# Keeping the third result and two blocks of each group in PSUM, moving x differences and v's low halves to VectorE, and tile 0's sums to SyncE's queue

## The edit

- `EARLY_SETS` = 8 sets (0 to 7) are made in tile 0 by POOL; before, 6 were, and the other four in groups 1 to 8 of pair 1 (now sets 8 and 9, in groups 1 to 4). The first stream loads now wait for the stores of sets 6 and 7, before for those of 4 and 5.
- In tile 0 SP issues the loads of raw blocks and the stores of sums; before, POOL did.
- c21 is written over P4 in its PSUM bank. In the wide groups the blocks of k = 0 and k = 2 are also written over P2 and P4 and are cast and split from there. So PE's P6 and P7 of the group after wait for `unit_lo[0]` and `unit_lo[2]`; before, for `first_read` and `c21_ready`. In the gated groups P7 waits for `unit_made[0]`.
- In a wide group DVE's `next_x` and `low_block(p, i, 2)` now come at the group's end, and ACT's cast of block 2 too.
- The four differences of x and the low halves of v, before on POOL, are on DVE.

```diff
-    WIDE_SETS = UP2
-    GATED_SETS = GV
+    EARLY_SETS = 8
...
+        def block_at(i, k):
+
+            if i >= G and k in (0, 2):
+                return part_bank(i, P2 if k == 0 else P4)
+            return act[:, curve_slot(i, k), :]
+
...
         def load_raw(eng, c):
+
+            if c < 2:
+                eng.wait_ge(bank_full, before(0, ("value", 2 * c + 1)) + 1)
+                eng.wait_ge(plain_stored[c], SET_DMAS)
+            elif c < EARLY_SETS:
+                eng.wait_ge(sums_stored[c - 2], SET_DMAS)
             raw = sums_raw(c).rearrange("p (j q n) -> p j q n", j=2, q=4)
             for q in range(4):
-                eng.dma_start(raw[:, :, q, :], quarter_of(c, q)).then_inc(
-                    (raw_loaded if c < GV else raw_wide_loaded)[c % 2], 16)
+                eng.dma_start(raw[:, :, q, :], quarter_of(c, q)).then_inc(raw_loaded[c % 2], 16)
 
         block = ctx.enter_context(nc.Block())
 
...
             store_plain(0)
+            load_raw(sp, 0)
             sp.wait_ge(unit_ready, RAW_UNITS)
             load_v(2, TILE)
+            store_plain(1)
+            load_raw(sp, 1)
             load_block(7)
-            store_plain(1)
             store_plain(2)
             load_block(8)
             store_plain(3)
             load_block(9)
             store_plain(4)
+            store_sums(0)
             load_block(10)
+            load_raw(sp, 2)
             store_plain(5)
+            store_sums(1)
             load_block(11)
+            load_raw(sp, 3)
             load_block(12)
             store_plain(6)
+            store_sums(2)
             load_block(13)
+            load_raw(sp, 4)
             load_block(14)
             store_plain(7)
+            store_sums(3)
+            load_raw(sp, 5)
+            store_sums(4)
             load_block(15)
+            load_raw(sp, 6)
             load_block(16)
             store_plain(8)
+            store_sums(5)
+            load_raw(sp, 7)
+            store_sums(6)
             store_plain(9)
+            store_sums(7)
 
             for c in range(GV, SETS):
                 sp.wait_ge(plain_stored[c], SET_DMAS)
             sp.wait_ge(bank_full, BANKS)
-            load_raw(sp, GV)
-            load_raw(sp, GV + 1)
+            sp.wait_ge(combined_ready, EARLY_SETS)
+            load_raw(sp, EARLY_SETS)
+            load_raw(sp, EARLY_SETS + 1)
             for p in range(1, PAIRS + 1):
                 sp.wait_ge(xop_lo, PARTS * p)
                 load_v(2 * p + 1, TILE if p < PAIRS else SHORT)
                 if p == 1:
                     store_tile(0, 0, out_rows, out_turned, 0)
-                    store_sums(GV)
-                    sp.wait_ge(sums_stored[GV], SET_DMAS)
-                    load_raw(sp, GV + 2)
+                    store_sums(EARLY_SETS)
...
-            def free_raw(c):
-                if c < 2:
-                    pool.wait_ge(bank_full, before(0, ("value", 2 * c + 1)) + 1)
-                    pool.wait_ge(plain_stored[c], SET_DMAS)
-                else:
-                    pool.wait_ge(sums_stored[c - 2], SET_DMAS)
-
             def load_group(p, i):
...
-            free_raw(0)
-            load_raw(pool, 0)
-            for c in range(GV):
-                if c == 0:
-                    free_raw(1)
-                    load_raw(pool, 1)
+            for c in range(EARLY_SETS):
                 add_sums(c)
-                if 0 < c < GV - 1:
-                    free_raw(c + 1)
-                    load_raw(pool, c + 1)
                 split_sums(c)
-                pool.wait_ge(combined_ready, c + 1)
...
-            def split_v(t, width):
-                hi, lo = (vt2_hi, vt2_lo) if t % 2 == 0 else (vt_hi, vt_lo)
-                pool.wait_ge(vt_hi_ready, t - 1)
-                nc.gpsimd.tensor_tensor(lo[:, :, 0:width], vt[:, :, 0:width], f32(hi[:, :, 0:width]),
-                                        ALU.subtract).then_inc(vt_ready, 1)
-
...
-                        c = GV + (i - 1) // 2
+                    if p == 1 and 0 < i <= 2 * (SETS - EARLY_SETS):
+                        c = EARLY_SETS + (i - 1) // 2
...
-                    if i == V_LOW_AT[0]:
-                        split_v(2 * p + 1, TILE if p < PAIRS else SHORT)
-                    if i == V_LOW_AT[1] and p < PAIRS:
-                        split_v(2 * p + 2, TILE)
...
-                        if g == 4 and p < PAIRS:
-                            pool.wait_ge(xs_ready, 4 * p + 4)
-                            nc.gpsimd.tensor_tensor(x_t1, xt2[:, 0, :], xt[:, 0, :], ALU.subtract).then_inc(x_diff, 1)
-                            nc.gpsimd.tensor_tensor(x_t3, xt2[:, 1, :], xt2[:, 0, :], ALU.subtract).then_inc(x_diff, 1)
-                        if g == 5 and p < PAIRS:
-                            pool.wait_ge(x_diff, 4 * p + 1)
-                            nc.gpsimd.tensor_tensor(x_t2, xt2[:, 1, :], x_t1, ALU.subtract).then_inc(x_diff, 1)
-                            pool.wait_ge(x_diff, 4 * p + 3)
-                            nc.gpsimd.tensor_tensor(x_t4, xt[:, 1, :], x_t2, ALU.subtract).then_inc(x_diff, 1)
...
-                nc.scalar.copy(h_hi[:, unit_slot(i, k), :], act[:, curve_slot(i, k), :]).then_inc(unit_hi[k], 1)
+                nc.scalar.copy(h_hi[:, unit_slot(i, k), :], block_at(i, k)).then_inc(unit_hi[k], 1)
...
                         act_e.wait_ge(c21_ready, n)
-                        curve(p, i, 2, ACT.Tanh, c21)
+                        curve(p, i, 2, ACT.Tanh, part_bank(i, P4))
                         act_e.wait_ge(c12_ready, n)
                         curve(p, i, 1, ACT.Tanh, c12)
+                        cast_block(p, i, 2)
...
-                nc.vector.tensor_tensor(h_lo[:, slot, :], act[:, curve_slot(i, k), :], f32(h_hi[:, slot, :]),
+                nc.vector.tensor_tensor(h_lo[:, slot, :], block_at(i, k), f32(h_hi[:, slot, :]),
                                         ALU.subtract).then_inc(unit_lo[k], 1)
...
-                nc.vector.tensor_tensor(c21, u_sum[i % 2], part_bank(i, P4), ALU.add).then_inc(c21_ready, 1)
+                nc.vector.tensor_tensor(part_bank(i, P4), u_sum[i % 2], part_bank(i, P4), ALU.add).then_inc(c21_ready, 1)
...
                 if g == 5:
+                    dve.wait_ge(xs_ready, 4 * p + 4)
+                    nc.vector.tensor_tensor(x_t1, xt2[:, 0, :], xt[:, 0, :], ALU.subtract).then_inc(x_diff, 1)
+                    nc.vector.tensor_tensor(x_t3, xt2[:, 1, :], xt2[:, 0, :], ALU.subtract).then_inc(x_diff, 1)
                     low_operand(p, (B11,))
+                    dve.wait_ge(x_diff, 4 * p + 1)
+                    nc.vector.tensor_tensor(x_t2, xt2[:, 1, :], x_t1, ALU.subtract).then_inc(x_diff, 1)
                 if g == 6:
+                    dve.wait_ge(x_diff, 4 * p + 3)
+                    nc.vector.tensor_tensor(x_t4, xt[:, 1, :], x_t2, ALU.subtract).then_inc(x_diff, 1)
                     low_operand(p, (T1, B21))
                 if g == 7:
...
                         low_block(p, i - 1, 1)
+                        if i == V_LOW_AT[0]:
+                            split_pair_v(2 * p + 1, TILE if p < PAIRS else SHORT)
+                        if i == V_LOW_AT[1] and p < PAIRS:
+                            split_pair_v(2 * p + 2, TILE)
                     elif i == G:
                         turn(p)
                     else:
                         add_u(p, i)
-                        low_block(p, i - 1, 2)
                         add_t(p, i)
                         low_block(p, i - 1, 1)
-                        if p < PAIRS:
-                            next_x(p, i - G)
-                        else:
-                            last_x(i - G)
 
                     slot = act[:, curve_slot(i, 0), :]
                     if i >= G:
                         dve.wait_ge(curve_ready[0], unit_count(p, i, 0))
                         dve.wait_ge(product_done, products(p, i, P2))
-                        nc.vector.tensor_tensor(slot, part_bank(i, P2), slot, ALU.subtract).then_inc(first_read, 1)
+                        nc.vector.tensor_tensor(part_bank(i, P2), part_bank(i, P2), slot,
+                                                ALU.subtract).then_inc(first_read, 1)
...
                         low_block(p, i, 0)
                         dve.wait_ge(curve_ready[2], unit_count(p, i, 2))
                         dve.wait_ge(c21_ready, group_base(p) + i + 1)
-                        nc.vector.tensor_tensor(act[:, 2, :], c21, act[:, 2, :], ALU.subtract).then_inc(unit_made[2], 1)
+                        nc.vector.tensor_tensor(part_bank(i, P4), part_bank(i, P4), act[:, 2, :],
+                                                ALU.subtract).then_inc(unit_made[2], 1)
+                        if p < PAIRS:
+                            next_x(p, i - G)
+                        else:
+                            last_x(i - G)
+                        low_block(p, i, 2)
...
```

(67 more changed lines are left out.)

3 lines of the change are left out of this document (removed).

## What the kernel has to compute

```python
# q, k, v: (1, 6016, 256) f32; two feed-forward layers, 1536 gated and 2048 tanh units
qn = q / (norm(q, axis=1) + 1e-6);  kn = k / (norm(k, axis=1) + 1e-6)
a = softmax(kn.transpose(0, 2, 1) @ qn / tau)         # 256 x 256
x = (v @ a).reshape(6016, 256)
xn = x / sqrt(mean(x * x, -1) + 1e-6) * rms_g
y = (silu(xn @ w_gate) * (xn @ w_val)) @ w_out        # 256 -> 1536 -> 256
h = y @ moe2_w_in                                     # 256 -> 2048
out = (h - tanh(h)) @ moe2_w_out                      # 2048 -> 256
```

## Baseline

| | before |
|---|---|
| median of 3 runs | 1240.96 us (1239.03 to 1242.14) |
| profiled execution, its own time | 1239.94 us |
| span in the profile | 1238.1 us |
| PE busy | 1142.4 us, 92% |
| DVE busy | 929.4 us, 75% |
| POOL busy | 653.7 us, 53% |
| ACT busy | 637.0 us, 51% |
| idle of PE ahead of products with x_ops (L2027) | 26.6 us, 22.8 of it "issue" |
| idle ahead of products with y_ops (L2027) | 15.7 us, 11.6 of it on DVE y_ops L1768 |
| idle ahead of down blocks to y_acc, to out_acc (L2009) | 18.3 and 16.7 us; 10.3 of it on POOL h_lo L884 |
| DVE h_lo L1717, POOL w_in L899, mean | 863 ns, 1551 ns |
| chain that ended last | PE 57%, DVE 19%, issue 8%, POOL 8%, ACT 6%, DMA 2% |

### Profiler output for the unedited kernel

The page is one execution under the profiler, slowest core; times in us unless marked ns, Lnnn a source line. Parts: engine busy times, 40 slices in busy tenths (PEclk is TensorE's granted clock), DMA queues, the critical chain, the costliest instruction groups (busy, mean ns, idle before and its releaser), DMA issues.

```text
span 1238.1 us, 15417 instructions
## 1 busy us (share of the span) xinstructions
PE 1142.4 (92%) x5018; PEld 917.5 (74%) x5018; DVE 929.4 (75%) x1280; ACT 637.0 (51%) x1081; POOL 653.7 (53%) x544
## 2 busy tenths in 40 slices
PE   9998828979899999998999998999999999899999
PEld 8877616757676877676877676787777688677898
DVE  6888925857878777887777787877688777777766
ACT  8855603435665445664444666444565544565322
POOL 4637765862566454466455357545357545356410
PEclk9999968989999999999999999999999999999999
DMA  9677556652223654223653322654222453332462
GB/s 375 211 242 262 183 162 193 187 201 102 103 102 92 164 153 137 73 98 102 154 153 136 103 73 98 151 152 140 102 102 69 132 153 136 104 124 89 125 170 84
DMA packets 135360, 176.12 MB, mean 142 GB/s; under 512 B 92400, under 2 KB 106864, under 8 KB 122480
## 3 DMA queue, kind: packets, MB, share of 16 engines
q0 software_dynamic: 20160, 124.79, 30.4%
q1 hardware_dynamic: 114688, 49.83, 14.6%
q10 hardware_dynamic: 432, 0.52, 0.1%
HBM read 147.98 MB, written 27.13 MB: 141 GB/s over the span
## 4 chain that ended last, share of the span: by engine, by line
PE 57%; DVE 19%; issue 8%; POOL 8%; ACT 6%; DMA 2%; SPq 0%; ACTq 0%; DVEq 0%; POOLq 0%
PE ring L2027 23%; PE out_acc L2009 9%; PE y_acc L2009 9%; PE ring L2112 6%; DVE h_lo L1717 3%; POOL w_in L899 2%; DVE act L1883 2%; PE y_acc L1940 2%; PE y_acc L2146 2%; DVE w_in L1733 2%; DVE x_ops L1634 2%; PE ring L2043 1%; POOL h_lo L884 1%; DVE w_in L1743 1%; DVE w_in L1728 1%
## 5 line engine op out<-in xcount | busy, mean ns | idle before, releaser
L2027 PE MATMUL ring<-x_ops,stream 128*128 128x512 f32 x1260 | 311.0, 393 | 26.6 <-issue 22.8
L2027 PEld LDWEIGHTS ring<-x_ops,stream 128*128 128x128 f32 x1260 | 238.3, 190 | 81.1 <-issue 23.5
L899 POOL TENSOR_TENSOR w_in<-w_in 128x512 f32<-128x512 f32 x100 | 155.1, 1551 | 243.0 <-DVE w_in L1728 242.6
L1717 DVE TENSOR_TENSOR h_lo<-act,h_hi 128x512 fp32r<-128x512 f32 x240 | 207.2, 863 | 67.9 <-ACT h_hi L1170 67.1
L2027 PE MATMUL ring<-y_ops,stream 128*128 128x512 f32 x840 | 216.3, 398 | 15.7 <-DVE y_ops L1768 11.6
L1156 ACT ACTIVATE act<-w_in 128x512 f32<-128x512 f32 x180 | 112.5, 633 | 220.7 <-POOL h_lo L884 119.3
L2009 PE MATMUL y_acc<-h_hi,wd 128*128 128x512 f32 x560 | 197.7, 400 | 18.3 <-DVE h_lo L1717 18.3
L1170 ACT CAST h_hi<-act 128x512 fp32r<-128x512 f32 x280 | 170.1, 622 | 82.2 <-DVE act L1872 41.9
L2009 PE MATMUL out_acc<-h_hi,wd 128*128 128x512 f32 x560 | 192.8, 394 | 16.7 <-POOL h_lo L884 10.3
L2027 PEld LDWEIGHTS ring<-y_ops,stream 128*128 128x128 f32 x840 | 154.9, 189 | 65.9 <-issue 21.2
L2009 PEld LDWEIGHTS y_acc<-h_hi,wd 128*128 128x128 f32 x560 | 105.2, 188 | 56.5 <-DVE h_lo L1717 33.8
(11 more groups left out here) (289 smaller groups left out, 1871.1 us busy)
## 6 DMA issues: line engine op xcount, KB each, us to landing
stream<-combined POOLq DMA_DIRECT2D x100, 1024.0 KB, 5.1
stream<-combined POOLq DMA_DIRECT2D x20, 512.0 KB, 4.4
combined<-wg SPq DMA_DIRECT2D x12, 512.0 KB, 8.1
combined<-wg POOLq DMA_DIRECT2D x12, 512.0 KB, 4.3
qk_in<-in_k_dram SPq DMA_DIRECT2D x9, 512.0 KB, 8.6
qk_in<-in_q_dram SPq DMA_DIRECT2D x9, 512.0 KB, 9.8
v_in<-in_v_dram SPq DMA_DIRECT2D x72, 64.0 KB, 2.4
combined<-wu SPq DMA_DIRECT2D x8, 512.0 KB, 5.6
```

Source lines behind the costliest of these rows:

```text
L899: nc.gpsimd.tensor_tensor(c22, u_sum[i % 2], t_sum, ALU.add).then_inc(c22_ready, 1)
L1717: nc.vector.tensor_tensor(h_lo[:, slot, :], act[:, curve_slot(i, k), :], f32(h_hi[:, slot, :]), ALU.subtract).then_inc(unit_lo[k], 1)
L2027: ins = nc.tensor.matmul(part_bank(i, part), streamed(group_base(p) + i, s, w_part, at), made[:, 0 if x_part else 1, OPERAND[part], :], st ...
```

## Timing with the edit

New time over old: 1.0352, so slower.

| | before | changed |
|---|---|---|
| median of 4 runs | 1240.4 us (1239.03 to 1242.14) | 1284.76 us (1281.41 to 1285.68) |
| ratio | | 1.0352 (95% interval 1.0328 to 1.0376) |
| span of the profiled execution | 1238.1 us | 1282.3 us |
| PE busy | 1142.4 us | 1172.4 us |
| DVE busy | 929.4 us | 891.8 us |

The kernel became slower by 44 us, although DVE and POOL have less to do. PE has the same 5018 products and is busy 30 us longer.

What follows compares the result with a forecast made beforehand. The prediction took PE, busy for 92% of the span, to bound the kernel. Its terms, 17 - 2 + 8 + 7 + 7 - 12 = 25 us won, gave 1216 us, range 1198 to 1236 us.

Steps and rivals of the forecast that it cites:

- The gap ahead of pair 1 closes: Between tile 0 and pair 1: PE's wait of 22.8 us shrinks to near 6 us, a gain of 17 us.
- sets no longer hold up pair 1: In pair 1: sets 8 and 9 skip a store-then-load wait and two sets are no longer made, 8 us won.
- tile 0 gets a little slower: In tile 0: POOL's denser work slows DVE by about 2 us.
- Splits of v and PSUM operands free DVE and POOL of each other: In gated groups: v splits on DVE, PSUM operands meeting POOL less; 0.8 us for each of nine splits, 7 us won.
- Without the x differences POOL's h_lo no longer holds up PE: In wide groups: most of PE's 10.3 us idle time for POOL's h_lo goes, 7 us won.
- The longer wait of P7, a group's seventh product, costs 12 us: In wide groups: P7 waits for block 2's split behind `next_x`; 3 us lost in four pairs' two heaviest groups, 12 taken.
- The other side of my forecast: Wide groups and tile 0: bank holds stall PE 2 us in most groups, weights late: 1252 us; slower overall 0.07.

## Afterwards

### Why the prediction was wrong

I forecast 1216 us, a win of 25; measured were 1284.8 us, a loss of 44. The main cause is the place of `next_x` in DVE's order. `next_x` is DVE's work on the next pair's x, 2.2 to 4.3 us in seven of the eight wide groups of a pair. The change moved it from ahead of the making of a group's block 0 to the group's end. At the old place DVE would have idled anyway, waiting for the result c22 and a split, both on POOL, and for ACT's tanhs. At the new place `next_x` stands in the loop of waits that must close once per group: that loop took 12.9 us in a group where PE's own products take 10.2 us. The move alone, on the kernel before, took it from 1240.05 to 1291.16 us. Undoing it alone in the changed kernel took 1239.26 us in place of 1284.76 us, and DVE's idle time ahead of block 0's making fell from 149.8 to 21.7 us.

Point by point:

- *The gap ahead of pair 1 closes, sets no longer hold up pair 1, tile 0 gets a little slower: 17 + 8 - 2 = 23 us.* The mechanism was right and the sum nearly so: eight sets in tile 0 and SP's loads and stores, alone on the kernel before, took 1219.41 us, a win of 21 us. One term was mis-sized. Tile 0 became longer by 9.4 us with this part alone (PE finished it at 175.7 us, before at 166.3 us; in the changed kernel at 176.5 us), not by 2. It was not only POOL's denser work: in the changed kernel a weight block that SP issued at 104.16 us in place of 90.95 us, behind its waits for the sums, held ACT for 9.52 us and PE for 4.62 us. Other orders of SP were not tried. The other terms came near. The wait of 22.8 us ahead of pair 1 went whole, where I took 17 us of it, and a stop of 3.8 us came one group later. With that stop in it, pair 1's stretch from its start to its turn (the point where a pair passes from its gated to its wide groups) fell from 106.9 to 100.7 us, where I took 8 us.
- *Splits of v and PSUM operands free DVE and POOL of each other: 7 us.* The kernel with `next_x` back in the gap and both blocks back in SBUF kept the splits on DVE and the third result in its bank; it took 1219.72 us, the same as tile 0's part alone (1219.41 us). The equal times hide a win of 7.9 us ahead of the first turn, 0.6 us more up to the fifth, and a loss of 7 us behind it, 2.6 of them in a longer wait ahead of the short last tile's first product and the rest open. So about 7 us were won for a while, but not where I put them: nine splits of v at 0.8 us each was the wrong account, since with those splits back on POOL the first turn came only 0.7 us later than in the changed kernel (269.5 against 268.7 us). The right size was luck. The contention went in part: POOL's subtraction for block 1 fell from 1617 to 1290 ns, DVE's product for block 0 of a gated group from 1077 to 682 ns (682 ns also with v's splits on POOL, so it is the operand in PSUM that did it), and in the changed kernel DVE's splits took 684 ns with the block in PSUM against 894 ns with it in SBUF. But behind pair 1 PE's gated groups had hardly waited for it: 97.4 us became 95.7 us. The Trainium skill, "GPSIMD Engine Reference", section 1 "Specifications", says that GpSimd's SBUF interfaces are shared with VectorE and that VectorE instructions with two SBUF inputs contend. The trace agrees in part: 684 ns with one PSUM input, a mean of 894 ns with two from SBUF. Two inputs in SBUF alone do not slow an instruction: DVE's making of block 2 in the kernel before has two and took 684 ns.
- *Without the x differences POOL's h_lo no longer holds up PE: 7 us.* Those waits vanished from PE's list in the changed kernel (10.3 us before), yet they brought no time: with `next_x` in the gap and the blocks in SBUF the wide stage took 97.4 us against 96.5 us.
- *The longer wait of P7, a group's seventh product, costs 12 us.* This is the step that failed. I saw that P7 would wait for the split of block 2, and I saw `next_x` ahead of it. The kernel with tile 0's part alone took 1219.41 us, the changed one 1284.76 us, so what I had put at 12 us came to 65 us. I priced the wait as 3 us in the two heaviest groups, measured against PE's work between P4 and the next P7, and took the earlier links as fixed. They are not fixed: each group starts from the last one's delayed P7, so the loop repeats its excess in every wide group (2.7 us in the one that I followed). The group that I read as the second is the third, which changes nothing in the sum. I also did not ask what `next_x` had been doing at its old place: it filled a gap. With `next_x` in the gap the longer holds of the banks alone cost 19.5 us (1239.26 against 1219.72 us); its place costs 45.5 us on top.
- *The other side of my forecast* (1252 us, two banks held too long by 2 us in most wide groups, and tile 0's weights late behind SP's sums) named two real parts: the holds are the smaller part of the loss, and the late weight block came. It did not name the place of `next_x`.

So the 44 us are: 21 won by tile 0's part, nothing in sum by the moves to DVE and the third result, 19.5 lost by holding two banks until their blocks are split, 45.5 lost by the place of `next_x` (1240.4 - 21 + 19.5 + 45.5 gives 1284.4 us against 1284.76 measured; the sum closes because each run differs from the next by one of these parts, and is no further proof). The parts are not independent. In the changed kernel the moves to DVE are not free: undone alone they give back 12.5 us (1272.25 us). The x differences stand in `next_x`, and so in the loop; how the 12.5 us divide was not measured. Undone alone, the holds give back 25.7 us (1259.07 us); on the kernel before, both together cost 54 us (1294.05 us) where the place alone costs 51 us. The split between them depends on which is undone first.

The Trainium skill, "PSUM — Partial Sum Buffer", section "Summary: rules for kernel authors", says "Evacuate promptly — 2 MiB is tight". Its reason is the size of PSUM. The measured 19.5 us for holding two of the four ring banks longer point the same way, though here the price is PE's wait for a bank.

### What to carry to other kernels

When several engines run one loop in turns, draw the loop of waits from one group's instruction to the same instruction of the next, and add its links. Work that stands in a gap of that loop is free, and the same work inside the loop's longest path is paid in every round. Before side work is moved or put behind something, look at what the engine waits for at the old place: that idle time comes back when the work leaves. An engine's busy share says nothing of it; here DVE and POOL both had less to do (DVE 929.4 us before and 891.8 us after, POOL 653.7 and 564.3 us) and the kernel was 44 us slower. Equal times of two kernels don't show that their difference does nothing; compare them at several points of the run. And compare stages only between cuts at the same instruction.

### What the runs showed of the hardware

A short wait can cost PE more than itself. In the changed kernel PE stood 2.13 us ahead of the seventh product at 370.11 us. The next 12 down products took 4.35 us, where 12 take 2.73 us otherwise. It does not follow every wait: behind the one of 1.64 us that ended at 357.20 us the 12 down products began at 358.00 us and ended by 360.75 us. The windows around it, with the granted clock third from the end:

```profile
363.00:371.00 8.00, 5.87 (x25) 4.25 (x24) 6.87 (x10) 6.29 (x12) 2.59 (x2) 1.00 0.28 111
371.00:375.50 4.50, 4.50 (x15) 3.51 (x14) 1.29 (x2) 0.00 (x0) 3.42 (x3) 0.62 0.11 22
```

A granted clock of 0.62 is a stretch mostly at the 1.2 GHz level. Over the wide stage between the second and the third turn, with a granted clock of 0.92, the longer busy time makes 6.3 us of the 13.9 us lost. With `next_x` in the gap and the blocks in SBUF the clock stayed at 1.00 there.
